# A load moved to ScalarE's queue, a maximum in two pieces and a list turned earlier, in a fused attention and mixture-of-experts kernel

**Trace summary.** One profiled execution on the slowest core, in us unless ns is written; L12 is line 12 of the kernel. 1 busy time (PEld: TensorE's weight loads), 2 busy tenths in 40 slices (PEclk: granted clock), 3 DMA queues, 4 the chain that ended last, 5 costly groups with the idle time before them and its releaser, 6 DMA issues.

```text
span 363.5 us, 9091 instructions
## 1 busy us (share of the span) xinstructions
PE 326.4 (90%) x3264; PEld 235.2 (65%) x3265; DVE 172.5 (47%) x391; ACT 148.4 (41%) x344; POOL 101.0 (28%) x181
## 2 busy tenths in 40 slices
PE   0869899999999899989867799999999999999993
PEld 0557677767666763323327248888888888888882
DVE  2546777878777562560114678423231323222331
ACT  1456778778778532221110073223132222313131
POOL 5466576676754300000000000222121212121211
PEclk9978999999999999999996799999999999999998
DMA  7999999999999996999950920110101101110101
GB/s 302 358 422 417 418 346 352 375 358 349 362 413 418 434 392 250 384 403 437 400 227 2 357 107 3 58 58 29 58 29 58 50 37 46 40 58 29 58 31 61
DMA packets 15147, 81.64 MB, mean 225 GB/s; under 512 B 2312, under 2 KB 2312, under 8 KB 10512
## 3 DMA queue, kind: packets, MB, share of 16 engines
q1 hardware_dynamic: 11936, 73.08, 50.7%
q0 software_dynamic: 1920, 6.29, 4.5%
q10 hardware_dynamic: 1264, 1.92, 1.6%
HBM read 74.99 MB, written 6.29 MB: 224 GB/s over the span
## 4 chain that ended last, share of the span: by engine, by line
PE 67%; DMA 11%; DVE 7%; ACT 7%; issue 4%; SPq 2%; POOL 1%; DVEq 0%; ACTq 0%; POOLq 0%
PE ps L923 35%; DMA ring<-in_moe_w 7%; PE ps L642 6%; DMA ring<-in_vt 4%; PE ps L619 3%; DVE ps L1187 3%; ACT work L990 3%; PE ps L655 3%; PE ps L909 3%; PE ps L628 2%; PE ps L761 2%; PE ps L611 2%; ACT work L1005 2%; SPq L296 2%; PE ps L810 2%
## 5 line engine op out<-in xcount | busy, mean ns | idle before, releaser
L923 PE MATMUL ps<-high_w2b,hid_high 128*128 (+1 forms) x184 | 71.7, 390 | 0.0
L923 PE MATMUL ps<-low_w2b,hid_high 128*128 (+1 forms) x184 | 71.7, 390 | 0.0
L923 PE MATMUL ps<-high_w2b,hid_low 128*128 (+1 forms) x184 | 71.6, 389 | 0.0
L990 ACT ACTIVATE work<-ps,small 128x120 f32<-128x120 f32 x192 | 53.6, 362 | 33.8 <-DVE small L1191 33.2
L576 POOL DMA_INDIRECT out_x<-work,small x24 | 23.6, 981 | 143.3 <-DVE small L1414 88.0
L1421 DVE SCALAR_TENSOR_TENSOR hid_low<-ps,hid_high 128x1024 fp32r<-128x1024 f32 x26 | 31.8, 1224 | 57.3 <-ACT hid_high L1102 57.2
L1084 ACT ACTIVATE work<-ps,small 128x512 f32<-128x512 f32 x24 | 16.5, 689 | 94.7 <-PE ps L923 87.8
L642 PE MATMUL ps<-ring,work 121*64 121x65 f32 x768 | 34.5, 232 | 8.8 <-ACT work L1005 4.0
L642 PEld LDWEIGHTS ps<-ring,work 121*64 121x64 f32 x768 | 27.8, 141 | 18.7 <-issue 11.3
L923 PEld LDWEIGHTS ps<-high_w2b,hid_low 128*128 128x128 f32 x184 | 34.6, 188 | 7.3
L923 PEld LDWEIGHTS ps<-high_w2b,hid_high 128*128 128x128 f32 x184 | 34.6, 188 | 6.8
(11 more groups left out here) (231 smaller groups left out, 363.6 us busy)
## 6 DMA issues: line engine op xcount, KB each, us to landing
ring<-in_moe_w SPq DMA_DIRECT2D x12, 2048.0 KB, 16.2
ring<-in_qk SPq DMA_DIRECT2D x16, 1104.0 KB, 8.5
ring<-in_v SPq DMA_DIRECT2D x16, 780.0 KB, 6.5
ring<-in_moe_w SPq DMA_DIRECT2D x10, 512.0 KB, 18.4
x_or_g<-in_moe_w SPq DMA_DIRECT2D x2, 2048.0 KB, 9.5
ring<-in_vt SPq DMA_DIRECT2D x7, 384.0 KB, 5.5
comb<-in_vt SPq DMA_DIRECT2D x7, 384.0 KB, 5.6
whole_w2b<-in_moe_w SPq DMA_DIRECT2D x4, 512.0 KB, 9.1
```

What stands on the lines that cost most here:

```text
L923: last = pe.matmul(ps[:, 4 + u, :], hidden_part[:, u, m * P:(m + 1) * P], matrix[:, bass.ds(e * UNIT + m * DM, DM)], start=m == 0 and i == ...
L990: act.activation(probs[u][:, j, :], sc[u][:, j // 2, (j % 2) * KC:(j % 2 + 1) * KC], ACT.Exp, bias=negmax[u][:, j:j + 1], scale=float(D) * ...
```

**Old kernel.**

- median of 3 runs: 364.32 us (363.89 to 366.35)
- profiled execution, its own time: 365.38 us
- span of the profiled execution: 363.5 us, 9091 instructions
- mean granted TensorE clock: 0.974
- TensorE matmul (PE): busy 326.4 us, 90%
- TensorE weight load (PEld): busy 235.2 us, 65%
- VectorE (DVE): busy 172.5 us, 47%
- ScalarE (ACT): busy 148.4 us, 41%
- GpSimd (POOL): busy 101.0 us, 28%
- read from memory: 74.99 MB
- chain that ended last: PE 67%, DMA 11%, DVE 7%, ACT 7%, issue 4%

**Task.**

```python
# attention: block 32, window 16
k_sum = k.reshape(B, H, nb, block, D).max(axis=3)
v_sum = v.reshape(B, H, nb, block, D).mean(axis=3)
scores_l = np.where(abs(pos[:, None] - pos[None, :]) < window, scale * q @ k.T, -1e9)
scores_s = scale * q @ k_sum.T + np.log(block)
a = softmax(concat([scores_l, scores_s], -1))
x = a @ concat([v, v_sum], axis=2)             # then to (B * S, H * D)

# soft mixture
logits = x @ phi                                # (3072, 32)
d = softmax(logits, axis=0)                     # the maximum of each slot over all tokens
slot_input = (d.T @ x).reshape(E, S_per_e, D)
slot_out[e] = np.maximum(slot_input[e] @ w1[e], 0.0) @ w2[e]
x = softmax(logits, axis=1) @ slot_out

# mixture with one chosen expert per token
logits = normalised(x) @ normalised(expert_emb).T / tau
e = argmax(logits, axis=1)
out = softmax(logits)[e] * (np.maximum(x @ w1[e], 0.0) @ w2[e])
```

**Modification.** The third pair's vT load is issued by ScalarE, behind the first two, once VectorE has summed the first vT (first_vb); SyncE no longer waits there. The parameter loads leave ScalarE's queue and go into SyncE's, behind the loads of batch 2, pair 3. The maximum of each slot is taken in two pieces: columns 0 to 511 as soon as their last matmul is done, the other 256 behind all, and then the minimum of both (both are negated). TensorE turns the list of items ahead of the third part of w1 instead of the fourth, and has one more filler matmul between the two halves of the last soft expert pair. SyncE waits for the first part of w1 before it issues the loads of w2.

```diff
--- before.py
+++ after.py
@@ -128,6 +128,7 @@
         colmax4 = small[0:1, 232:360]
         colmax1 = small[0:1, 360:392]
         nmax = small[:, 392:393]
+        nmax_parts = small[:, 2302:2304]
         apart = small[:, 393:394]
         zpart = small[:, 394:395]
         zinv = small[:, 395:396]
@@ -226,7 +227,7 @@
         kmax_ready = sem("kmax_ready"); gaps_filled = sem("gaps_filled"); pair_started = sem("pair_started"); top_seq = sem("top_seq")
         scores_done = sem("scores_done"); max_ready = sem("max_ready"); exp_done = sem("exp_done")
         pT_done = sem("pT_done"); pT_ready = sem("pT_ready"); av_done = sem("av_done"); x_ready = sem("x_ready")
-        params_loaded = sem("params_loaded"); emb_loaded = sem("emb_loaded")
+        params_loaded = sem("params_loaded"); logits_low = sem("logits_low"); low_max = sem("low_max"); emb_loaded = sem("emb_loaded")
         unit_loaded = [sem(f"unit_loaded{k}") for k in range(2 * E)]
         last_half = [[sem(f"last_half{h}{u}") for u in range(2)] for h in range(2)]
         xT_done = sem("xT_done"); xT_even = sem("xT_even"); xT_odd = sem("xT_odd"); rs_seq = sem("rs_seq"); logits_part = sem("logits_part")
@@ -360,6 +361,8 @@
         block = ctx.enter_context(nc.Block())
 
 
+        PARAMS_BEHIND = (2, 3)
+
         @block.sync
         def _(sp):
             def load_qk(b, pair):
@@ -370,11 +373,8 @@
             def load_vT(b, pair):
 
                 n = b * NPAIR + pair
-                if n >= 2:
-                    if n > 2:
-                        sp.wait_ge(vb_ready, n - 2)
-                    else:
-                        sp.wait_ge(first_vb, 1)
+                if n >= 3:
+                    sp.wait_ge(vb_ready, n - 2)
                     sp.dma_start(vT[n % 2], vt[b, pair]).then_inc(vT_loaded[n % 2], 16)
 
             def load_v(b, pair):
@@ -389,6 +389,11 @@
                     load_qk(b, pair)
                     load_vT(b, pair)
                     load_v(b, pair)
+                    if (b, pair) == PARAMS_BEHIND:
+                        sp.dma_start(emb_sb[:, :], emb).then_inc(emb_loaded, 16)
+                        sp.dma_start(tau_sb, tau.rearrange("(a n) -> a n", a=1).broadcast_to([P, 1]))\
+                            .then_inc(emb_loaded, 16)
+                        sp.dma_start(phi_sb[:, :, :], phi.rearrange("(c p) s -> p c s", p=P)).then_inc(params_loaded, 16)
                     for kidx in range(EARLY):
                         if EARLY_BEHIND[kidx] == (b, pair):
                             load_unit(sp, kidx)
@@ -433,6 +438,7 @@
                     .then_inc(w1b_part[c], 16)
             n_used = load_experts(sp)
             with sp.If(n_used < FEW + 1):
+                sp.wait_ge(w1b_part[0], 16)
                 for c in range(4):
                     rows = slice(2 * c * P, 2 * (c + 1) * P)
                     sp.dma_start(whole_w2b[:, 0, c * UNIT // 4:(c + 1) * UNIT // 4].rearrange("p (c n) -> p c n", n=DM),
@@ -663,6 +669,8 @@
                         last = pe.matmul(flat[b * SLOTS:(b + 1) * SLOTS, 4 * BANK + lo:4 * BANK + hi],
                                          phi_sb[:, c, :], xT_of(c)[:, b, lo:hi], start=c == 0, stop=c == DC - 1,
                                          tile_position=(0, b * SLOTS))
+                    if c == DC - 1 and hi == BANK:
+                        last.then_inc(logits_low, 1)
                 last.then_inc(logits_part, 1)
 
             def batch(b, last_batch):
@@ -804,6 +812,8 @@
                     pe.wait_ge(unit_loaded[4 * pr + 3], 16)
                 for m in range(4):
                     if pr == E // 2 - 1 and m % 2 == 0:
+                        if m:
+                            keep_at_work(1, 1, comb[:, 0:BANK // SLOTS, :].rearrange("p q s -> p (q s)"))
                         for u in range(2):
                             pe.wait_ge(last_half[m // 2][u], 32)
                     for j in range(4):
@@ -865,9 +875,9 @@
                     matrix = ring[:, bass.ds(r * UNIT, UNIT)].rearrange("p (c f) -> p c f", c=DC)
                 for c in range(DC):
                     if isinstance(r, int):
+                        if c == 2:
+                            list_T()
                         pe.wait_ge(w1b_part[c], 16)
-                        if c == DC - 1:
-                            list_T()
                     for f in range(2):
                         at = f * 2 * SLOTS if isinstance(r, int) else 0
                         last = pe.matmul(ps[at:at + 2 * SLOTS, 2 + f, :], soT2[:, c, :],
@@ -1007,9 +1017,8 @@
 
             for n in range(2):
                 act.dma_start(vT[n], vt[0, n]).then_inc(vT_loaded[n], 16)
-            act.dma_start(emb_sb[:, :], emb).then_inc(emb_loaded, 16)
-            act.dma_start(tau_sb, tau.rearrange("(a n) -> a n", a=1).broadcast_to([P, 1])).then_inc(emb_loaded, 16)
-            act.dma_start(phi_sb[:, :, :], phi.rearrange("(c p) s -> p c s", p=P)).then_inc(params_loaded, 16)
+            act.wait_ge(first_vb, 1)
+            act.dma_start(vT[0], vt[0, 2]).then_inc(vT_loaded[0], 16)
             exps(0, 0)
             with act.Fori(0, B - 1) as b:
                 batch(b, False)
@@ -1247,8 +1256,13 @@
                     link(dve.tensor_tensor(emb_sq, emb_sb, emb_sb, ALU.mult))
                     link(dve.tensor_reduce(enorm[:, 0:1], emb_sq, X, ALU.add))
                     dve.tensor_scalar(enorm[:, 0:1], enorm[:, 0:1], TINY, None, ALU.max).then_inc(emb_squares, 1)
+            dve.wait_ge(logits_low, 1)
+            dve.tensor_reduce(nmax_parts[:, 0:1], flat[:, 4 * BANK:5 * BANK], X, ALU.max, negate=True)\
+               .then_inc(low_max, 1)
+            dve.wait_ge(low_max, 1)
             dve.wait_ge(logits_part, DC)
-            dve.tensor_reduce(nmax, flat[:, 4 * BANK:4 * BANK + S], X, ALU.max, negate=True).then_inc(lmax_ready, 1)
+            link(dve.tensor_reduce(nmax_parts[:, 1:2], flat[:, 5 * BANK:4 * BANK + S], X, ALU.max, negate=True))
+            dve.tensor_tensor(nmax, nmax_parts[:, 0:1], nmax_parts[:, 1:2], ALU.min).then_inc(lmax_ready, 1)
             dve.wait_ge(lmaxT_done, 1)
             link(dve.tensor_reduce(colmax1, ps[0:1, 6, 0:P].rearrange("p (b s) -> p s b", b=B), X, ALU.min))
             dve.tensor_copy(colmax4.rearrange("p (b s) -> p b s", b=B), colmax1.unsqueeze(1).broadcast_to([1, B, SLOTS]))\
```

**Forecast.** TensorE was taken to bound the attention stage, with a nearly serial chain of engines and weight transfers behind it. 364.3 - 2.6 - 1.7 - 0.35 - 0.5 gave about 359.2 us, range 356.3 to 362.8.

**Outcome.** Faster: a run takes 0.76% less time than it did.

| | before | after |
|---|---|---|
| median (lowest to highest) | 363.91 us (362.44 to 368.2), 20 runs | 361.89 us (358.81 to 365.6), 20 runs |
| ratio after / before, 95% interval | | 0.9924 [0.9903, 0.9946] |
| span of the profiled execution | 363.5 us | 360.4 us |
| mean granted TensorE clock of it | 0.974 | 0.979 |

The ratio leaves out the slow runs, those over 1.5% above the fastest of their kernel (one before, two after), and the medians are over all. The ratio of 0.9924 is 2.8 us of 363.9, the medians lie 2.0 us apart; 5.1 us had been forecast, so about half of it came.

What follows compares the result with a forecast made beforehand.

Steps and rivals of the forecast that it cites:

- the likelier call, over 1% faster: Whole kernel: faster by over 1% given chance 0.65, within 1% 0.29, slower 0.06.
- The stall of 2.6 us goes away: Attention, before TensorE's second pair: third vT load on ScalarE's queue lands before GpSimd is free at about 16 us; -2.6 us.
- The low clock behind the stall: Attention, 24 to 50 us: mean clock 0.88 after the stall, worth up to 3.1 us; 1.7 us counted.
- Time won early should be carried through: From attention to the end: a nearly serial chain of TensorE, ScalarE, VectorE and weight transfers keeps time won early.
- The maximum of each slot in two pieces: Between TensorE's logits and the exponential: of the 0.96 us reduction, 256 columns and a small minimum are left; -0.35 us.
- The filler matmul between the last soft halves: Before the last soft matmuls: halves TensorE's 2.26 us gap; 1 to 1.5 us if the clock stays up, 0.5 counted.
- The list turned earlier and SyncE's wait before the w2 loads: Chosen expert: the list only changes places on TensorE, w2b transfers still come before ScalarE wants them; no gain, no loss.

Runs made afterwards that it cites:

- the filled kernel: Kernel before with two filler matmuls between the last soft halves and five, not two, ahead of the first w1 matmul: 362.40 us, ratio 0.9963 to the kernel before.

**Why the forecast sum was too large, and what made the gain.**

The kernel became 2.8 us faster by the ratio (0.9924 [0.9903, 0.9946]) and 2.0 us by the medians (363.91 to 361.89 us); the forecast was 5.1 us, from 364.3 to 359.2. The time lies within the stated range of 356.3 to 362.8 us, but the likelier call, over 1% faster, did not come, and the two steps that the sum rested on were partly right by luck.

**Main cause.** The loads of the small parameters at the start delayed the load of the third pair's v columns (vT); GpSimd sums these before it makes the copy that TensorE waits for. Moving the parameters away won the start. This was measured in kernels whose gaps of TensorE behind the soft experts are filled with filler matmuls (their results are not used; they keep TensorE at work), so that its clock varies less there. In such a kernel moving the parameters alone led to 360.41 us, ratio 0.9897 [0.9854, 0.994] to the kernel before, and the whole start of the change (parameters and vT load) to 360.21 us, ratio 0.9902 [0.9865, 0.994]; with neither it took 362.40 us, 0.9963 [0.994, 0.9986]. So the start is worth 2.2 us with the gaps filled (0.6 to 3.8, an estimate from the two intervals), and in the time no part of it is shown to come from the vT load's move. The traces do show a part: with that load moved too, the logits of the soft mixture end at 134.03 us, without at 134.93, in one execution each. That the gain showed in the time of the changed kernel is owed to one filler matmul: without it the changed kernel took 364.75 us, and with only the start changed the kernel took 363.76 against 363.68 us.

**The stall of 2.6 us goes away: the size was right, the reason was not.** TensorE began the second pair at 21.77 us instead of 24.33. The prediction blamed SyncE's backlog and took ScalarE's queue for the cure; that the parameters left that queue was only named in passing. In the filled kernel the stall was 3.00 us. There, with the vT load moved to ScalarE's queue behind the parameters, the kernel took 369.61 us, 1.4% more than the kernel before, and TensorE stood for 9.19 us. With the parameters moved and the vT load left in SyncE's queue the stall was 0.89 us: the load was usable 8.7 us after its issue, in the same queue with the same backlog, where the kernel before took 10.4. A smaller miss goes with it: the load was to be there before GpSimd is free at 16 us, but GpSimd could start only at 17.19, and its own sums, not ScalarE's vsum, were then the last thing that the copy waited for. The rate of the transfers from 11 to 15 us rose from 290 to 421 GB/s when the small rows were gone. The Trainium skill, "DMA: Bandwidth & Descriptors", section "Why small descriptors are slow (HBM only)", says that every packet carries a fixed overhead, which weighs on short rows. The 290 GB/s agree in kind, but the engines' busy share was also lower, 0.82 instead of 1.00, and such an overhead does not make them idle. The section "Queues, rings and completion order" of the same page of the Trainium skill says that a DMA engine consumes the descriptors of one ring in order; the load that became usable 17.0 us after its issue behind the parameters agrees.

**The low clock behind the stall: the mechanism was right, the size partly luck.** From 24 to 50 us the mean clock rose from 0.88 to 1.00, and the lead grew from 2.56 us to 4.23 us at the end of the logits, 1.7 us as had been counted. But by GpSimd's copies of the block sums only 1.2 us of it came there (a lead of 3.7 us at the fourth pair of heads, 34.17 against 37.91 us, and 3.8 at the fourteenth), net of a new stall of 1.00 us. The other 0.5 us came between the fourteenth and the fifteenth (98.91 to 105.33 against 102.67 to 109.60 us), with the clock at 1.00 in both kernels; the forecast named nothing there, and the cause was not found.

**"Time won early should be carried through": this step failed.** With only the start changed, the lead was 4.1 us at the end of the logits, 3.4 at the first matmul with w1 of the chosen expert, 2.2 at the end of these matmuls, 2.0 at the end of that profiled execution, and nothing that can be told in the time of 12 runs. Two things took it back. First, the wait for w1 is longer in every trace that has the parameters in SyncE's stream: from ScalarE's issue to the first w1 matmul 6.45 us in the changed kernel and 6.0 to 6.6 in five others, against 5.28 in the kernel before and 5.2 to 5.5 in three others without it. SyncE then issues its first part 0.45 us behind ScalarE, not 0.05, and the part that TensorE needs first is SyncE's: by the median its two parts landed 6.4 us after their issue in the changed kernel and ScalarE's two after 5.5, where the kernel before had 6.0 for both. Why SyncE is late was not found. Putting SyncE's wait before the w2 loads and the place of the list back did not shorten it (6.55 us). Second, TensorE's clock fell to half speed, 1.2 of 2.4 GHz, in the gaps around the last soft weights and w1: the mean from 184 to 212 us was 0.82 before, 0.76 with the start alone, 0.70 in the changed kernel without the filler, 0.82 with it. These are values of one execution each. Over whole timed runs the mean clock was 0.978 before, 0.9765 with the start alone, 0.975 without the filler and 0.984 in the changed kernel. The clock regained from 24 to 50 us alone should have lifted the mean by some 0.009 (an estimate: 0.12 times 26 us of 364), so the kernel with only the start changed lost it again elsewhere. The Trainium skill, "TensorE: Matmul & The Clock Gate", section "What's actually happening", says that activity releases a throttle that is on by default, and that the moment varies from run to run; the spread of the changed kernel's runs, from a clock of 0.993 and 359.1 us to one of 0.975 and 363.3 us, agrees.

**The maximum of each slot in two pieces: 0.35 us counted, 0.04 found.** The last four matmuls over the upper 256 columns run side by side and end only 0.36 us after the first reduction starts, and that takes 0.69 us; the second takes 0.42 and the minimum, to its end, 0.19. So VectorE, not TensorE, ends the stretch; the exponential begins 1.02 us behind TensorE's last logits matmul instead of 1.06.

**The filler matmul between the last soft halves: 0.5 us counted, too little in the changed kernel.** It was to halve the gap before the last soft matmuls and shortened it from 2.26 to 1.45 us (2.10 in the changed kernel without it), and kept them and the routing matmuls behind them at full speed (1.92 and 1.52 us; 3.60 and 2.44 without it). Without it the changed kernel took 364.75 us, ratio to the kernel before 0.9992 [0.9956, 1.0029], apart from the 0.9924 [0.9903, 0.9946] with it. But on the kernel before, with the old start, the filler, the list, the wait and the maximum together brought 0.998 [0.9951, 1.0008]. The parts do not add up one by one: the start brought about nothing alone, the rest 0.2%, both 0.76%.

**The list turned earlier and SyncE's wait before the w2 loads: no gain, no loss, as forecast, within what was measured.** With both put back the changed kernel took 361.62 us, ratio 0.9947 [0.9918, 0.9976], against 0.9924 [0.9903, 0.9946]; the intervals overlap.

**What to carry to other kernels.**

Before a late transfer is moved to another queue, look at what stands in that queue: here small rows at the start cost more than their bytes, for a load behind them in their own queue and in the rate of all transfers, and moving them to a later time was the whole gain that the times show. A lead won early has to be followed to the end, past every wait for weights, where TensorE's clock can take it back; here the gain showed only with those gaps shortened by filler matmuls. Splitting a reduction pays only if the first piece can end before the producer does.

**What the runs showed of the hardware.**

- A load of 384 KB behind phi's 128-byte rows in the same queue was usable after 17.0 us; with the small rows gone, after 8.7 us even in the queue with the backlog.
- An idle gap of 2.10 us was followed by 16 matmuls at half speed (3.60 us), one of 1.45 us by the same at full speed (1.92 us), in one execution each; in the kernel before, a gap of 2.26 us was followed by full speed there and by half speed from 6 us after it, and with only the start changed a gap of 2.57 us was followed by full speed as well (1.92 us). So what a gap costs can't be read from its length alone.
